# A sigmoid split between two engines: exp and add one on ScalarE, reciprocal on VectorE

## The edit

`sig` is no longer one Sigmoid instruction on ScalarE. ScalarE writes exp(-o) to a new tile `eS`, adds one in a second instruction (which waits for the first), and VectorE takes the reciprocal of all 320 columns into `sig`. That instruction stands on VectorE at the end of steps 1 and 5, behind `g_low`, and waits for ScalarE. ScalarE's wait for `x_ready` becomes one for the reciprocal before. All ScalarE functions of the kernel that need a table are then Exp.

```diff
@@ exp_gate (ScalarE) @@
                 act.wait_ge(o_in[k], (t + 1) * 16)
-                if not (isinstance(u, int) and u == 0):
-                    act.wait_ge(sm["x_ready"], u)
-                act.activation(sig[:, :], oS[k][:, :], ACT.Sigmoid).then_inc(sm["e_ready"], 1)
+                act.wait_ge(sm["sig_done"], u + 1)
+                act.activation(eS[:, :], oS[k][:, :], ACT.Exp, scale=-1.0).then_inc(sm["exp_done"], 1)
+                act.wait_ge(sm["exp_done"], u + 1)
+                act.activation(eS[:, :], eS[:, :], ACT.Copy, bias=1.0).then_inc(sm["e_ready"], 1)
@@ outputs (VectorE) @@
-                dve.wait_ge(sm["e_ready"], u + 3)
+                dve.wait_ge(sm["sig_done"], u + 2)
@@ new function (VectorE) @@
+            def sigmoid(t, k):
+
+                u = t * 2 + k
+                dve.wait_ge(sm["e_ready"], u + 3)
+                dve.reciprocal(sig[:, :], eS[:, :]).then_inc(sm["sig_done"], 1)
@@ ahead (VectorE, before the loop) @@
             def ahead(t):
+                sigmoid(t, 0)
                 scan(t, 0, 0)
...
                 weigh(t, 1, 1)
+                sigmoid(t, 1)
                 lo_dense(0)
                 outputs(t, 1)
@@ body (VectorE, step p, q = p % 4) @@
+                        elif q == 1:
+                            sigmoid(t + 1, k)
                         elif q == 2:
                             outputs(t + 1, k)
-                        elif q == 3:
+                        else:
                             new_state(t + 1, k)
```

More of the change, by code:

```diff
@@ L171, in build @@
         oS = [sb1(f"oS{i}", [P, DM]) for i in range(2)]
+        eS = sb1("eS", [P, DM])
         sig = sb1("sig", [P, DM])
@@ L242, in build @@
             "acc2_ready base_ready bias_set c_ready cb_ready const_in dc_ready den_done e_ready eb_ready ex_ready "
-            "fill0 g_done gate_dve gate_exp gate_lf gate_pe gate_step gate_tr gates_in gh_done "
+            "exp_done fill0 g_done gate_dve gate_exp gate_lf gate_pe gate_step gate_tr gates_in gh_done "
             "gl_done h2_ready h_ready hh_done hl_done idx_ready idxs_ready int_ready int_used l2_done "
@@ L246, in build @@
             "pool_passed pool_set prefill prep r_done rank_ready recip_done route_step "
-            "row_ready s_done s_ready scan_done tab_T tab_in tok_done u_done vp_half vp_ready vpp_ready "
+            "row_ready s_done s_ready scan_done sig_done tab_T tab_in tok_done u_done vp_half vp_ready vpp_ready "
             "w1_hi w1_lo w2_hi w2_lo wg_in wi_cv wi_lo wo_cv wo_lo ws_done x2_ready "
@@ L802, in _ @@
             dve.sem_inc(sm["xl_ready"], 1)
+            dve.sem_inc(sm["sig_done"], 1)
             dve.sem_inc(sm["int_used"], 1)
```

## The program it belongs to

```python
# attention: B=4, H=8, S=768, D=40; every step t
    h_tilde = einsum('bhde,bhe->bhd', C, q_t)
    denom = maximum(abs(nq), 1.0)
    o = 1.0 / (1.0 + np.exp(-o_gate[:, :, t]))
    y[:, :, t] = o * h_tilde / denom
# x = y as (3072 tokens, 320)
# layer 1: h = x @ w_in (320x2048); g = 0 | (h+1)^2/4 | h; x = g @ w_out
# layer 2: logits = x @ w_gate; expert = argmax, gate = softmax at the argmax;
#          out = gate * (relu(x @ w1[e]) @ w2[e])
```

## Where the time went without the edit

| what | value |
|---|---|
| median of 3 runs | 842.48 us |
| the profiled execution: its own time, its span | 841.28 us, 839.5 us |
| busy over the span: PE, DVE, ACT, POOL | 764.7, 590.1, 423.9, 313.3 us |
| ACT table loads before `sig` (L622) and before the routing's exponential (L660) | 11 of 1283 ns, 11 of 1283 ns |
| `sig` on ACT, 128x320 (L622) | 24 of 462 ns |
| a unit 1 at step 5 (timeline): ACT square ends, DVE ends `g_l` | 254.97 us, 255.40 us |
| the same unit: last `xs` multiply starts, takes; transposes start on PE | 261.51 us, 0.49 us; 262.71 us |
| the same step 5: DVE copy of 128x2 (L954), scalar op of 128x2 (L957) | 1.26 us, 0.59 us |
| PE waits in 60 to 500 us, all | 3.7 us |

### Its profile

The page is one execution under the profiler, slowest core; times in us unless marked ns, Lnnn a source line. Parts: engine busy times, 40 slices in busy tenths (PEclk is TensorE's granted clock), DMA queues, the critical chain, the costliest instruction groups (busy, mean ns, idle before and its releaser), DMA issues.

```text
span 839.5 us, 17158 instructions
## 1 busy us (share of the span) xinstructions
PE 764.7 (91%) x5762; PEld 743.2 (89%) x5762; DVE 590.1 (70%) x986; ACT 423.9 (50%) x649; POOL 313.3 (37%) x296
## 2 busy tenths in 40 slices
PE   2888999999999999999999999616999999999994
PEld 1888999999999999999999999506998999999994
DVE  4555768788888888787878784536676777776750
ACT  3024445454554546464545455315666676676751
POOL 3342534544545344444443434332222333231111
PEclk9999999999999999999999999957999999999998
DMA  7942222333232223222222200058753344627200
GB/s 214 310 142 74 76 89 82 96 90 103 86 98 76 88 73 88 73 88 89 73 89 73 89 1 17 16 177 242 235 177 102 111 116 170 205 80 234 83 20 5
DMA packets 40274, 91.28 MB, mean 109 GB/s; under 512 B 6782, under 2 KB 24322, under 8 KB 38827
## 3 DMA queue, kind: packets, MB, share of 16 engines
q1 hardware_dynamic: 36346, 81.69, 31.4%
q0 software_dynamic: 3888, 9.08, 3.8%
HBM read 105.63 MB, written 9.33 MB: 137 GB/s over the span
## 4 chain that ended last, share of the span: by engine, by line
PE 84%; DVE 6%; DMA 3%; issue 3%; ACT 2%; SPq 0%; POOLq 0%; POOL 0%; DVEq 0%; ACTq 0%
PE bank L1238 22%; PE bank L1250 21%; PE bank L1426 13%; PE bank L1374 8%; PE bank L1193 5%; PE bank L1388 3%; PE bank L1184 3%; PE bank L1201 2%; DVE w_l L1039 2%; PE bank L1210 2%; ACT w_h L715 1%; PE bank L1266 1%; PE bank L1264 1%; PE bank L1265 1%; DMA tab<-slot_table,rowi 1%
## 5 line engine op out<-in xcount | busy, mean ns | idle before, releaser
L508 POOL TENSOR_TENSOR g_t<-u_t,r_t 128x512 f32<-128x512 f32 x96 | 135.9, 1416 | 259.0 <-ACT u_t L642 259.0
L637 ACT ACTIVATE r_t<-bank,neg 128x512 f32<-128x512 f32 x96 | 66.0, 688 | 188.1 <-PE bank L1238 188.1
L1250 PE MATMUL bank<-wo_h,g_h 128*128 128x328 f32 x384 | 127.3, 331 | 1.2 <-DVE g_l L927 1.2
L921 DVE TENSOR_SCALAR u_t<-bank 128x512 f32<-128x512 f32 x96 | 66.2, 689 | 82.2 <-ACT r_t L637 51.6
L1250 PE MATMUL bank<-wo_h,g_l 128*128 128x328 f32 x384 | 120.2, 313 | 0.0
L1250 PE MATMUL bank<-wo_l,g_h 128*128 128x328 f32 x384 | 120.1, 313 | 0.0
L574 POOL DMA_INDIRECT out_x<-ob,idx_tok x31 | 37.5, 1209 | 183.8 <-ACT ob L751 170.3
L642 ACT ACTIVATE u_t<-u_t,half 128x512 f32<-128x512 f32 x96 | 69.5, 724 | 39.5 <-DVE u_t L921 38.3
L857 DVE TENSOR_TENSOR_SCAN W<-W,cst 128x512 f32<-128x512 f32 x48 | 83.5, 1743 | 3.7 <-DMA W<-decays 3.7
L1238 PE MATMUL bank<-xT_h,wi_h 128*128 (+1 forms) x384 | 78.6, 287 | 1.6 <-issue 1.6
L1426 PE MATMUL bank<-w_h,h_h 128*128 128x320 f32 x248 | 78.1, 315 | 1.1 <-DVE h_l L1059 1.1
(11 more groups left out here) (211 smaller groups left out, 1934.5 us busy)
## 6 DMA issues: line engine op xcount, KB each, us to landing
raw<-in_w SPq DMA_DIRECT2D x12, 1280.0 KB
W<-decays SPq DMA_DIRECT2D x24, 512.0 KB, 5.1
raw<-in_w SPq DMA_DIRECT2D x12, 1024.0 KB
raw2n<-in_w SPq DMA_DIRECT2D x7, 1280.0 KB
raw1n<-in_w SPq DMA_DIRECT2D x7, 1024.0 KB
raw<-in_w SPq DMA_DIRECT2D x24, 256.0 KB
qG<-in_q SPq DMA_DIRECT2D x24, 180.0 KB
qT<-in_qt SPq DMA_DIRECT2D x48, 80.0 KB
```

The lines of the kernel that those rows point to most:

```text
L508: pool.tensor_tensor(g_t[p % 2][:, :], u_t[p % 2][:, :], r_t[p % 2][:, :], ALU.add).then_inc(sm["g_done"], 1)
L637: act.activation(r_t[p % 2][:, :], bank_h[p % 2][:, :], ACT.Relu, bias=neg1[:, 0:1]).then_inc(sm["r_done"], 1)
L921: dve.tensor_scalar(u_t[p % 2][:, :], bank_h[p % 2][:, :], 1.0, -1.0, ALU.min, ALU.max).then_inc(sm["u_done"], 1)
L1250: mm = pe.matmul(bank_acc[tt][:, 0:DL], l[p % 4][:, c], r[:, f, :], start=f == 0 and a == 0, stop=f == NT1 - 1 and a == 2)
```

## Expected

TensorE was taken as the loop's limit (79.99 of 80 us busy). Late xs, about 1 us and 0.5 us, made 1.4 us per block, 15 us over 11 blocks: 857 us, 8 times in 10 between 844 and 878.

## Measured

Slower: a run takes 1.5% more time than it did.

| | before | after |
|---|---|---|
| median | 842.32 us (4 runs, 841.28 to 842.89) | 852.9 us (4 runs, 852.46 to 856.42) |
| ratio after to before | | 1.0147, 95% interval 1.0127 to 1.0168 |
| profiled execution: span | 839.5 us | 850.5 us |
| DVE busy over the span | 590.1 us | 626.3 us |
| ACT busy over the span | 423.9 us | 405.1 us |

By the two medians the change costs 10.6 us. The profiled pair differs by 11.0 us, and the ratio on record, 1.0147, is larger than that of the two medians (1.0126) and would make it 12.4 us; over all sixteen executions of the changed kernel on record the median is 855.0 us. ScalarE has 19 us less to do, VectorE 36 us more.

A forecast was written before the change was run, and what follows sets the result against it.

The forecast's parts named there:

- The price of the reciprocal: VectorE, per unit: 6.2 ns a column from two narrow reciprocals, so 320 columns take about 2.1 us.
- the prediction's way to the other side: Reciprocal takes only about 0.5 us, slack ahead of the transpose absorbs it, time stays at 842.5 us; within 0.2%: chance 0.12.
- VectorE's sum: VectorE's busy time in the loop rises from 66.02 to about 70.4 us of 80.
- The slack: Idle before the clamp, 1.20 us, is used up; xs late by about 1 us (step 1's reciprocal) and 0.5 (step 5's).
- the routing's small operations: Step 5, VectorE: they took 2.1 us because of two long ones (1.26 and 0.59) and should take less when later.
- The wait of VectorE for ScalarE: Step 1: VectorE ends g_l at 276.70, but exp and add on ScalarE last to about 277.15.
- ScalarE is off the path: Loop: 22 table loads saved (28 us) and an extra instruction of about 0.45 us per unit give back nothing by themselves.
- Clamp and g_l: VectorE in the loop: both come later, harmlessly, since TensorE needs them a step or more after.
- The start and the end: Before the loop VectorE has idle time at both places; the routed experts are untouched.

## Afterwards

### Why the prediction was right

The prediction said 857 us (844 to 878), slower; measured were 852.9 us, 10.6 us slower than before (12.4 by the ratio on record, 1.0147). **The main cause is that the gated output of a unit, xs, reaches TensorE too late in every block, because a reciprocal of 320 columns, 2.15 us long, was put ahead of it in VectorE's program order, behind a wait of 0.46 us for ScalarE.** A block of the dense layer is 8 steps; the outputs of two units are transposed by TensorE, one in step 3 and one in step 7. TensorE hardly waited in the loop before (in a stretch of 80 us it was busy for 79.99); after, it idles 0.80 us ahead of the transpose of step 3 and 0.33 in step 7, so a block takes 40.81 us for 39.67. The waits of the transposes' weight loads for xs went from 1.4 to 13.9 us. With a copy in the reciprocal's place and the same wait the time was 846.07 us, and a reciprocal that nobody reads, put into the old kernel at the same places, made 849.67 us of 842.66.

All kernels line up by that wait, and still better by the length of a block (the distance of two transposes eight blocks apart, over 8):

| kernel | weight loads wait for xs | a block | time over before |
|---|---|---|---|
| the old one | 1.4 us | 39.67 us | 0 |
| gate by tanh on ScalarE alone, one step earlier | 1.0 us | 39.67 us | 0.2 us |
| changed kernel, copy for the reciprocal | 3.9 us | 39.89 us | 3.4 us |
| gate by tanh on ScalarE alone | 4.8 us | 40.01 us | 3.9 us |
| changed kernel, exp one step earlier | 7.6 us | 40.23 us | 4.8 us |
| changed kernel, both at the head of steps 0 and 4 | 7.6 us | 40.50 us | 6.8 us |
| the old one with an extra reciprocal | 9.5 us | 40.39 us | 7.0 us |
| the changed kernel | 13.9 us | 40.81 us | 10.6 us |

(Why the two with 7.6 us differ in the length of a block is open. The one with both moved to the head of the step also shows 2.7 us in 10 short gaps ahead of the weight loads of `Vp` and `WS`, but the old kernel shows 1.9 us in 9 of the same. The times are differences of medians; the ratios on record put the two rows above the last at 7.9 and 5.6 us, so their order is not shown by the times.)

Point by point:

- *The price of the reciprocal.* It was taken from two narrow ones (166 ns for 2 columns, 203 for 8: 6.2 ns a column) as 2.1 us. It took 2.15. Taken as any other operation of 320 columns (0.49 us) the change would have looked free, and the prediction's way to the other side said so; but with a copy in the reciprocal's place, 0.87 us in the loop, it still cost 3.4 us. The Trainium skill, page "VectorE: DVE Perf Modes", section "First, the fixed hardware budget", says that Reciprocal runs as an iterative divide with a repeat count of 8; it gives no cost for it, and the 6.25 ns a column are this trace's.
- *VectorE's sum.* The prediction had VectorE come from 66.02 to about 70.4 us of 80; measured were 69.01. The sum was wrong and came near by luck: 80 us hold four reciprocals, so by its own price it should have been about 74.4. What made up for it were other operations that took less time because fewer of them met GpSimd's work: over the whole kernel the reciprocals added 51.7 us, and VectorE's busy time rose by only 36.2. Nothing in the forecast of the time hangs on this sum.
- *The slack.* xs was said to end 0.8 to 1.2 us after TensorE wants it in step 3, and about 0.5 late in step 7. Measured: 0.80 and 0.33. This is the term that was a little too large: 1.4 us a block, 15 over 11 blocks, against 1.14 us in each block from the third on and less in the first two (0.7 and 0.2), 11.1 in all. For step 5 the forecast counted on the routing's small operations taking less, and they did: from the start of the first to the end of the fourth it was 2.17 us (255.32 to 257.49) and is 0.57 (304.12 to 304.69). In step 2 there was little of such help. The g_l operation took 0.67 us where it had taken 1.25, since it no longer fell together with GpSimd's multiplication into `Cb`; most of that was lost again to the first operation on `den`, which now falls together with GpSimd's addition and takes 0.67 us for 0.17, in step 6 too (0.65).
- *The wait of VectorE for ScalarE.* Predicted as part of the push (VectorE free at 276.70, its input at 277.15); measured 22 waits of 0.46 us. With exp and the addition moved one step earlier, and nothing else, the wait was gone and the time was 847.45 us.
- *ScalarE is off the path.* Half right. The saved table loads are worth nothing: with all of them gone and the gate's two instructions out of the way, the old kernel took 843.95 us beside 843.71. But the extra instruction of 0.47 us was not off the path: made on ScalarE alone, at the old place, the gate by tanh and a multiply-add took 846.57 us for 842.66, since it pushes the relu of step 2, and behind it VectorE's clamp and xs, by 0.5 us, where xs had ended only 0.17 us ahead of the transpose (282.43 and 282.60 us). In the changed kernel this doesn't show, because the reciprocal holds the clamp back longer (to 284.75 us, the relu had ended at 283.89). ScalarE was busy half of the time; its share said nothing of the one place where it is late.
- *Clamp and g_l.* They come later too and were said to do no harm; in the changed kernel TensorE has no wait for g_l between 60 and 500 us.
- *The start and the end.* The loop's first matmul begins 1.35 us later after the change (68.64 for 67.29 us). In the six other kernels it began between 67.80 and 69.12, and at 68.61 and 69.12 in the two with nothing new on VectorE; with one trace of the old kernel it stays open whether the change has a part in it, and it is at most that much. From the last transpose of xs to the end it was 338.7 us before and 337.3 after, a part that the change doesn't touch; in the other kernels it was 336.8 to 338.7.

What stays open: moving the reciprocal into idle time removed the stall only in the half of the block without routing. There xs ended 0.26 us ahead of the transpose; in the other half VectorE had no idle time left, the transposes came 20.73 us apart for 19.76, and the kernel took 850.47 us. In that half VectorE's sum is the limit, not the place alone. A kernel with the reciprocal of the second unit outside the steps that do routing was not tried, so it isn't shown that the whole loss can be avoided with the reciprocal on VectorE.

### What to carry to other kernels

Where TensorE is busy all the time, as here, work taken off another engine gives nothing back (19.9 us less on ScalarE: no time that can be measured), and work put on another can still cost: as long as the engine has idle time left, not by its sum, but by what it pushes on the way to the next operand that TensorE needs. Read that distance in the timeline (here 0.17 us, with 1.20 us of idle ahead of it) at the place of the insertion, on each engine that gets an instruction there, also on the one that is busy half of the time. Price an operation by the same operation at two widths, not by others of its width.

### What the runs showed of the hardware

- A reciprocal on VectorE costs 6.25 ns a column in f32: 166 ns for 2, 203 for 8, 2153 for 320, and nearly the same wherever it stood (2140 to 2156 ns).
- Some operations of VectorE stretch where GpSimd works at the same time: a copy of 128x2 took 1.26 us while GpSimd added (255.19 to 256.56 us), and 0.10 us where it came later; a copy of 128x320 took 0.32 us with GpSimd idle and 0.87 in the loop. Others do not: the reciprocal took 2.15 us (282.68 to 284.83) with GpSimd at work all but its last 0.08 us (282.00 to 284.75), and the clamp out of TensorE's bank took 0.69 us at 257.57 beside GpSimd's multiplication (257.22 to 257.96). The Trainium skill, page "SBUF — State Buffer", section "SBUF: two separate sides", has the two engines share a port pair that one of them holds for a whole instruction, and names the operations of VectorE that want it: those in a two-port mode, and those with two inputs in SBUF. The trace agrees: the stretched ones are copies, a `tensor_scalar` and operations with two inputs in SBUF, and the reciprocal has one. So a delay can win back a part of itself, as it did in step 5, or lose more, as at `den`.
- A table load of ScalarE shows as 1283 ns and nothing more: in step 5 before the change it stands from 254.99 to 256.27 us, the instruction ahead of it ends at 254.97 and the one behind begins at 256.28. The Trainium skill, page "ScalarE: Activation LUTs", section "What ACT_TABLE_LOAD costs", adds a drain of about 1380 ns per switch; this trace doesn't show it between these instructions, and goes by 1283 ns. Its section "Table sets: the hidden batching unit" has tanh in the set of exp, and the runs agree: with tanh in place of Sigmoid one table load is left in the whole kernel.
